# Turning attention outputs into rows and logits: three fp32r terms instead of f32 matmuls

## The edit

The outputs are no longer copied as f32. ScalarE writes them rounded to fp32r (`o_hi`), VectorE subtracts that from PSUM (`o_lo`, the new `cut_o`), and GpSimd splits `iw` once into `iw_hi` and, for the logit columns, `iw_lo`. A turn is then three fp32r matmuls a block: `o_hi` with all of `iw_hi` (146 columns, one of them padding), `o_hi` with `iw_lo` (18 columns), `o_lo` with `iw_hi` (146 columns). The past outputs of the next step wait for the subtraction instead of the copy. The last step keeps its f32 matmuls. Some semaphores are merged.

```diff
+RW = P + NL + 1
-            o_t = sb("o_t", [P, 2, HC * P], at=att)
+            o_t = sb("o_t", [P, HC * P], at=att)
+            o_hi = sb("o_hi", [P, 2, HC * P], F32R, at=att)
+            o_lo = sb("o_lo", [P, 2, HC * P], F32R, at=att)
+            iw_hi = sb("iw_hi", [P, HP, RW], F32R, at=att)
+            iw_lo = sb("iw_lo", [P, HP, RW - P], F32R, at=att)
...
+            pool.wait_ge(wr_in, 32)
+            nc.gpsimd.tensor_copy(iw_hi[:, :, RW - 1], zero[:, 0:HP])
+            nc.gpsimd.tensor_copy(iw_lo[:, :, NL], zero[:, 0:HP])
+            nc.gpsimd.tensor_copy(iw_hi[:, :, 0:P + NL], iw[:]).then_inc(iw_cut, 1)
+            pool.wait_ge(iw_cut, 1)
+            nc.gpsimd.tensor_tensor(iw_lo[:, :, 0:NL], iw[:, :, P:], iw_hi[:, :, P:P + NL].bitcast(F32), ALU.subtract).then_inc(iw_cut, 1)
...
             def copy_o(n):
                 act.wait_ge(o_done, n + 1)
-                nc.scalar.copy(o_t[:, n % 2, :], ps_o[:, 0:HC * P]).then_inc(o_copied, 1)
+                nc.scalar.copy(o_hi[:, n % 2, :], ps_o[:, 0:HC * P]).then_inc(o_copied, 1)
...
+            def cut_o(n):
+
+                dve.wait_ge(o_copied, n + 1)
+                nc.vector.tensor_tensor(o_lo[:, n % 2, :], ps_o[:, 0:HC * P], o_hi[:, n % 2, :].bitcast(F32),
+                                        ALU.subtract).then_inc(o_cut, 1)
...
             for n in range(STEPS):
                 decay_q(n)
+                if n >= 2:
+                    cut_o(n - 2)
                 mask(n)
                 states(n, chain)
...
+            cut_o(STEPS - 2)
...
                 if n >= 1:
-                    pe.wait_ge(o_copied, n)
+                    pe.wait_ge(o_cut, n)
...
             def turn_rows(n):
 
-                pe.wait_ge(o_copied, n + 1)
+                hp = n % HP
+                pe.wait_ge(o_cut, n + 1)
...
                 for c in range(HC):
-                    last = pe.matmul(ps_r[:, c * (P + NL):(c + 1) * (P + NL)], o_t[:, n % 2, c * P:(c + 1) * P], iw[:, n % HP, :],
-                                     start=True, stop=True)
+                    cols, at = slice(c * P, (c + 1) * P), c * RW
+                    pe.matmul(ps_r[:, at:at + RW], o_hi[:, n % 2, cols], iw_hi[:, hp, :], start=True, stop=False)
+                    pe.matmul(ps_r[:, at + P:at + RW], o_hi[:, n % 2, cols], iw_lo[:, hp, :], start=False, stop=False, skip_group_check=True)
+                    last = pe.matmul(ps_r[:, at:at + RW], o_lo[:, n % 2, cols], iw_hi[:, hp, :], start=False, stop=True)
                 last.then_inc(rows_done, 1)
```

More of the change, by code:

```diff
@@ L264, in program @@
         wr_in = sem("wr_in")
-        ident_in = sem("ident_in")
-        cap_in = sem("cap_in")
         zeros_set = sem("zeros_set")
@@ L281, in program @@
         o_copied = sem("o_copied")
+        o_cut = sem("o_cut")
+        iw_cut = sem("iw_cut")
         rows_done = sem("rows_done")
@@ L471, in _ @@
                     sp.dma_start(iw[:, :, P:], w_route.rearrange("(h p) n -> p h n", p=P)).then_inc(wr_in, 16)
-                    sp.dma_start(iw[:, :, 0:P], repeat(consts[:, _COLS["ident"][0]:], 1, HP)).then_inc(ident_in, 16)
+                    sp.dma_start(iw[:, :, 0:P], repeat(consts[:, _COLS["ident"][0]:], 1, HP)).then_inc(wr_in, 16)
             load_table(HP)
             sp.dma_start(small[:], consts[:, NTABLE:NTABLE + NSMALL]).then_inc(small_in, 16)
-            sp.dma_start(cap_i[:], capacity.partition_broadcast(P)).then_inc(cap_in, 16)
+            sp.dma_start(cap_i[:], capacity.partition_broadcast(P)).then_inc(small_in, 16)
             for n in range(STEPS // 2 + 1):
@@ L526, in _ @@
             pool.dma_start(x[N:N + 1, 0:DM], zero[0:1, 0:DM]).then_inc(zero_row, 16)
+            pool.wait_ge(wr_in, 32)
[4 more added lines that the diff above has]
+            nc.gpsimd.tensor_tensor(iw_lo[:, :, 0:NL], iw[:, :, P:], iw_hi[:, :, P:P + NL].bitcast(F32), ALU.subtract).then_inc(iw_cut, 1)
             pool.wait_ge(table_in[HP], 16)
-            pool.wait_ge(small_in, 16)
-            pool.wait_ge(cap_in, 16)
+            pool.wait_ge(small_in, 32)
             nc.gpsimd.tensor_copy(before_b[:], const("before"))
@@ L664, in copy_last_o @@
             def copy_last_o():
-                n = STEPS - 1
                 for c in range(HC):
                     act.wait_ge(o_done, STEPS + c)
-                    nc.scalar.copy(o_t[:, n % 2, c * P:(c + 1) * P], last_out(c)).then_inc(o_copied, 1)
+                    nc.scalar.copy(o_t[:, c * P:(c + 1) * P], last_out(c)).then_inc(o_copied, 1)
             def copy_o(n):
                 act.wait_ge(o_done, n + 1)
-                nc.scalar.copy(o_t[:, n % 2, :], ps_o[:, 0:HC * P]).then_inc(o_copied, 1)
+                nc.scalar.copy(o_hi[:, n % 2, :], ps_o[:, 0:HC * P]).then_inc(o_copied, 1)
             def copy_rows(n):
                 b, half, hp, k = n // (2 * HP), n % (2 * HP) // HP, n % HP, n // HP
-                both = ps_r[:, 0:HC * (P + NL)].rearrange("p (c w) -> p c w", c=HC)
+                both = ps_r[:, 0:HC * RW].rearrange("p (c w) -> p c w", c=HC)
                 act.wait_ge(rows_done, n + 1)
@@ L684, in copy_rows @@
                 else:
-                    nc.scalar.copy(lg_parts[:, k % 2, hp], both[:, :, P:]).then_inc(parts_copied, 1)
+                    nc.scalar.copy(lg_parts[:, k % 2, hp], both[:, :, P:P + NL]).then_inc(parts_copied, 1)
                 act.wait_ge(rows_stored[2 * half + hp // 2], b * 16 + 16)
@@ L898, in add_last_part @@
             def add_last_part(k):
-                both = ps_r[:, 0:HC * (P + NL)].rearrange("p (c w) -> p c w", c=HC)
+                both = ps_r[:, 0:HC * RW].rearrange("p (c w) -> p c w", c=HC)
                 dve.wait_ge(rows_done, STEPS)
-                nc.vector.tensor_tensor(logits[:, k * HC:(k + 1) * HC, 0:NL], logits[:, k * HC:(k + 1) * HC, 0:NL], both[:, :, P:],
+                nc.vector.tensor_tensor(logits[:, k * HC:(k + 1) * HC, 0:NL], logits[:, k * HC:(k + 1) * HC, 0:NL], both[:, :, P:P + NL],
                                         ALU.add).then_inc(logits_copied, 1)
@@ L1355, in last_turn_rows @@
                     pe.wait_ge(o_copied, n + c + 1)
-                    last = pe.matmul(ps_r[:, c * (P + NL):(c + 1) * (P + NL)], o_t[:, n % 2, c * P:(c + 1) * P], iw[:, n % HP, :],
+                    last = pe.matmul(ps_r[:, c * RW:c * RW + P + NL], o_t[:, c * P:(c + 1) * P], iw[:, n % HP, :],
                                      start=True, stop=True)
@@ L1382, in turn_rows @@
             def turn_rows(n):
-                pe.wait_ge(o_copied, n + 1)
+                hp = n % HP
+                pe.wait_ge(o_cut, n + 1)
                 if n == 0:
-                    pe.wait_ge(wr_in, 16)
-                    pe.wait_ge(ident_in, 16)
+                    pe.wait_ge(iw_cut, 2)
                 else:
@@ L1430, in _ @@
                     turn_w()
+                if s == 2:
+                    pe.wait_ge(wr_in, 32)
                 if 2 <= s <= STEPS:
```

## The computation

```python
# attention: B=2, H=8, S=768, D=64
state = gamma * state + k_t (x) v_t
y_t = scale * q_t @ state
x = y.transpose(0, 2, 1, 3).reshape(1536, 512)
# layer 1: tokens with x @ w_skip > 0 go to expert argmax(x @ w_gate)
#          x + gate_w * (relu(x @ w1[e]) @ w2[e])
# layer 2: capacity 384 per expert
#          gate_w * (relu(x @ w1[e]) @ w2[e]), zero for dropped tokens
```

## The kernel as it stood

| what | value |
|---|---|
| median of three runs | 389.05 us |
| profiled execution | 389.41 us |
| its span | 387.6 us |
| TensorE (PE) busy | 375.0 us, 97% |
| weight loads (PEld) busy | 340.0 us, 88% |
| VectorE (DVE) busy | 267.3 us, 69% |
| ScalarE (ACT) busy | 171.2 us, 44% |
| granted TensorE clock | 1.0 of full speed throughout |

### Its profile

How to read it: one execution, slowest core, us unless ns; L and a number is a source line. 1 busy time by engine, 2 the same in 40 slices (tenths; PEclk the granted TensorE clock), 3 DMA queues, 4 the chain that set the end, 5 groups by cost and what they waited for, 6 DMA issues and landing times.

```text
span 387.6 us, 7552 instructions
## 1 busy us (share of the span) xinstructions
PE 375.0 (97%) x2864; PEld 340.0 (88%) x2864; DVE 267.3 (69%) x518; ACT 171.2 (44%) x218; POOL 99.6 (26%) x82
## 2 busy tenths in 40 slices
PE   4999999999999999999999999999999999999994
PEld 3888888788899899989989989989989899898983
DVE  2877778574999899999786748564484636647350
ACT  2344543515335424543442556545444655446410
POOL 1020000230432234142606888603022130020202
PEclk9999999999999999999999999999999999999999
DMA  7999999289999999999802289977566466330100
GB/s 272 355 378 381 340 340 324 60 279 413 390 387 390 391 372 381 340 335 340 326 1 88 82 293 306 346 276 272 179 241 248 155 261 207 141 137 0 54 0 36
DMA packets 56675, 98.04 MB, mean 253 GB/s; under 512 B 8628, under 2 KB 20788, under 8 KB 56512
## 3 DMA queue, kind: packets, MB, share of 16 engines
q1 hardware_dynamic: 46480, 82.90, 60.2%
q0 software_dynamic: 5088, 11.05, 8.5%
q10 hardware_dynamic: 5072, 3.61, 3.1%
HBM read 89.58 MB, written 12.68 MB: 264 GB/s over the span
## 4 chain that ended last, share of the span: by engine, by line
PE 94%; ACT 1%; DMA 1%; issue 1%; DVE 1%; POOL 0%; SPq 0%; ACTq 0%; DVEq 0%; POOLq 0%
PE ps_h L1487 40%; PE ps_y L1522 31%; PE ps_s L1323 4%; PE ps_u L1335 3%; PE ps_o L1378 3%; PE ps_r L1391 3%; PE ps_y L1534 3%; PE ps_t L1456 3%; PE ps_o L1370 2%; DMA table<-in_consts 1%; PE ps_h L1311 1%; PE ps_e L1447 1%; ACT w_hi L752 0%; POOL out L586 0%; PE ps_t L1574 0%
## 5 line engine op out<-in xcount | busy, mean ns | idle before, releaser
L1023 DVE TENSOR_TENSOR w_lo<-raw,w_hi 128x2048 fp32r<-128x2048 f32 x48 | 109.4, 2289 | 22.1 <-ACT w_hi L752 21.6
L752 ACT CAST w_hi<-raw 128x2048 fp32r<-128x2048 f32 x48 | 90.6, 1902 | 7.6 <-PE ps_y L1522 6.0
L1487 PE MATMUL ps_h<-x_f,raw 128*128 128x128 f32 x768 | 88.9, 276 | 0.8 <-ACT x_f L757 0.8
L1487 PEld LDWEIGHTS ps_h<-x_f,raw 128*128 128x128 f32 x768 | 87.9, 192 | 1.9 <-issue 1.0
L1522 PE MATMUL ps_y<-w_hi,h_hi 128*128 128x512 f32 x176 | 71.4, 406 | 0.0
L1034 DVE SCALAR_TENSOR_TENSOR h_lo<-ps_h,h_hi 128x512 fp32r<-128x512 f32 x48 | 33.2, 691 | 55.3 <-ACT h_hi L761 55.1
L761 ACT ACTIVATE h_hi<-ps_h 128x512 fp32r<-128x512 f32 x48 | 28.7, 598 | 93.0 <-PE ps_h L1487 93.0
L1522 PE MATMUL ps_y<-w_hi,h_lo 128*128 128x512 f32 x176 | 69.0, 392 | 0.0
L1522 PE MATMUL ps_y<-w_lo,h_hi 128*128 128x512 f32 x176 | 68.7, 390 | 0.0
L542 POOL DMA_INDIRECT xg<-x_rows,slot_id x22 | 32.1, 1457 | 132.1 <-DVE slot_id L982 58.4
L1522 PEld LDWEIGHTS ps_y<-w_hi,h_lo 128*128 128x128 f32 x176 | 33.0, 188 | 7.3
(11 more groups left out here) (198 smaller groups left out, 413.0 us busy)
## 6 DMA issues: line engine op xcount, KB each, us to landing
raw<-in_moe_w SPq DMA_DIRECT2D x64, 1024.0 KB, 7.6
q_t<-in_q_cols SPq DMA_DIRECT2D x16, 192.0 KB, 6.1
k_t<-in_k_cols SPq DMA_DIRECT2D x16, 192.0 KB, 6.2
x_rows<-rows ACTq DMA_DIRECT2D x8, 384.0 KB, 5.0
k_in<-in_k_rows SPq DMA_DIRECT2D x15, 192.0 KB, 6.3
v_in<-in_v_rows SPq DMA_DIRECT2D x15, 192.0 KB, 6.4
w_wide<-w_next SPq DMA_DIRECT2D x1, 2048.0 KB, 15.7
table<-in_consts SPq DMA_DIRECT2D x3, 192.0 KB, 5.1
```

Source lines behind the costliest of these rows:

```text
L752: nc.scalar.copy(w_hi[c], raw[:, 4 * job.par + c, :]).then_inc(hi_done[c], 1)
L1023: nc.vector.tensor_tensor(w_lo[c], raw[:, 4 * job.par + c, :], w_hi[c].bitcast(F32), ALU.subtract).then_inc(lo_done[c], 1)
L1487: last = pe.matmul(dst, wt[:, kk * QF + fb * P:kk * QF + (fb + 1) * P], xt[:, kk, :], start=(kk == 0 and z == 0), stop=(kk == KD - 1 and z ...
```

## A guess before measuring

The prediction took TensorE to bound the attention stage, its chain running without a gap. It added 4.1 us for the turning matmuls and about 1 us for VectorE's subtraction to 389.05 us, giving 394.2 us, range 390.0 to 399.5 us.

## Measured

The kernel now needs 1.6% more time.

The kernel after takes 395.28 us (394.98 to 395.76, five runs) against 389.05 us before: a ratio of 1.0158, with a 95% interval of 1.0141 to 1.0174, so 6.2 us slower. The profiled execution took 395.63 us.

A forecast was written before the change was run, and what follows sets the result against it.

The forecast's parts named there:

- The price of a matmul, read from the loads: TensorE's turns in attention: about 0.112 us per fp32r matmul whatever its columns; nine 1.01 against 0.74 us, +4.1 us in 15 steps.
- The other side: TensorE's turns: loads hide, columns alone set the pitch, nine matmuls take about 0.5 us; about 386.8 us, chance of faster 0.17.
- The second rival: TensorE's turns: narrow fp32r matmuls stream as slowly as f32 ones, time above 400 us; no separate chance given.
- The subtraction on VectorE: 384 columns a step, estimated 0.56 us, behind q's decay and ScalarE's copy; adds about 1 us at attention's last two steps.
- the scores and updates of the next step cover the subtraction in steady state: Attention before the last two steps: about 1.5 to 1.7 us of TensorE work is enough to cover the subtraction.
- The sum: Whole kernel: 389.05 + 4.1 for the matmuls + 1 for the subtraction = 394.2 us, all on the path.

## Looking back

### Why the prediction was right

**The main cause.** The change replaced six recorded f32 matmuls a step, 0.74 us, by nine fp32r matmuls of at most 146 columns, 0.96 us, and in a row of them each takes as long as the load of its 128 weight columns, 0.11 us, whatever its own width. In the kernel after the loads start 0.11 us apart throughout a turn. With the 18-column matmul of each block left out the kernel was 5.2 us faster (387.78 against 392.96 us), 0.115 us for each of 45; with that matmul widened to 146 columns it stayed where it was (393.13 us). The nine matmuls alone, without the subtraction on VectorE, made the kernel 3.9 us slower (392.96 against 389.06 us). The other cause is the new subtraction on VectorE: alone it made the kernel 3.2 us slower (392.28 us). The timed runs do not rank the two; the traces put 3.3 us to the matmuls and some 2.3 us to the subtraction (below).

That the 0.11 us is the weight load, and not a price of any matmul, is read from rows and not from a run that changed the weights of the turn. In the kernel before, twelve matmuls with bf16 weights of the same 128 columns take 0.47 us in the chain, 0.039 us each; and twelve with four-byte weights of 64 columns take 0.81 us, 0.067 us each (what else sets the pace of those was not tried):

```profile
42.51 0.81 PE ps_o L1378 x12
...
73.40 0.47 PE ps_e L1447 x12
```

The Trainium skill, "TensorE: Matmul & The Clock Gate", section "LDWEIGHTS (loading the stationary operand)", gives the load of P columns as P / 1.2 ns, thus 107 ns for 128 as an estimate by that page. The trace agrees for the four-byte weights of the turn, 0.11 us from load to load; the bf16 loads of 128 columns, a twelfth of 0.47 us apart, do not follow it.

**The price of a matmul, read from the loads: right.** The prediction took the load's time per column from two groups of the kernel before (191 ns for 128 columns, 136 ns for 64, so 0.86 ns a column and 110 ns for 128) and held that only a matmul as long hides it. That floor is what the runs show. It expected 0.27 us more a step; the round of TensorE, from scores to scores, grew by 0.22 us (3.95 against 3.73 us): the first of the nine takes 0.07 us in the chain and not 0.11 us. That makes 3.3 us in 15 steps by the trace, 3.9 us by the timed runs, against 4.1 us predicted.

**The other side: it did not come.** If columns alone had set the pitch, about 0.07 us for 146, the change would have gained. The fp32r matmuls of 256 columns that this rested on follow each other at 0.120 us, and there the column time and the load time lie too close together to tell which of the two binds. The matmul of 18 columns tells it. The second rival, that narrow fp32r matmuls stream as slowly as f32 ones, to above 400 us, did not come either: the kernel took 395.28 us, and 128 more columns in a third of the matmuls moved the time by 0.2 us where they were tried.

**The subtraction on VectorE: right in kind, too small.** The prediction added about 1 us, for the last two steps. With the subtraction and its waits kept and the f32 matmuls put back the kernel was 3.2 us slower (392.28 us; interval 2.0 to 4.3 us). In the traces TensorE's wait at the end of attention grew from 0.5 us to 1.6 us in the kernel after (1.8 us with the f32 matmuls): the subtraction stands in VectorE's queue behind the routing of the first nine blocks, and then behind ScalarE's store issue and copy. The step that was mis-sized is that the scores and updates of the next step cover the subtraction in steady state: in three of the rounds the issue of a store (0.37 us) goes ahead of the copy on ScalarE, the subtraction ends late, and the past outputs need about 0.2 us more.

**The sum.** The total predicted, 394.2 us, lies 1.1 us under the measured 395.28 us, and that it lies so near is in part luck: by the traces two errors cancel in part. The last turn of attention starts 6.1 us later in the kernel after (75.46 against 69.32 us). Of that 3.3 us are the fifteen turns, where 4.1 us were predicted; 0.5 us lie in the first rounds, which go at half pace for longer in that execution (below); the 2.3 us left fall to the subtraction (some 2.2 us of it were counted piece by piece in the kernel with the f32 matmuls put back), where about 1 us was predicted. The parts timed alone add up to 7.1 us and the change costs 6.2 us, a difference within the intervals of the two, about 1 us each way. The wait ahead of the last step but one is also shorter in the kernel after (0.55 us) than with f32 matmuls (0.77 us); why was not tried.

What stays open is the 0.5 us of the first rounds: no run was made on that.

### What to carry to other kernels

In a row of matmuls each one with four-byte weights of 128 columns costs at least the 0.11 us of its weight load, so a split into terms is counted in loads and not in columns: three fp32r terms of 146 columns or fewer (0.33 us a block) lose against one f32 matmul, recorded as two (0.25 us). At 512 columns, in the second layer, fp32r matmuls follow each other at 5.47/24 = 0.228 us, twice the load; no run compares the split with f32 there. A narrow correction term costs as much as a wide one as long as both are shorter than the load. A new elementwise step between a copy and the next writer of the same PSUM bank is priced from that writer's wait in the rounds where the two engines have other work queued ahead, and not from the mean round.

### What the runs showed that was not expected

The first rounds of attention run at about half pace, twelve score matmuls (as recorded) in 1.58 us and later in 0.87 us, while the granted clock reads 1.00 of full speed in the profile, before and behind the change of pace. It comes at a different time in each profiled execution: the first twelve scores at 0.87 us start at 12.49 us in the kernel without the subtraction, at 13.49 us in the kernel before and at 14.03 us in the kernel after, though nothing of the change runs on TensorE ahead of them, and TensorE had been busy without a gap since 7.03, 7.44 and 7.13 us. Between the traces of before and after that is 0.5 us of the 6.2 us. It may be a part of the spread among runs of one kernel (0.5 to 3.9 us): the profiled execution with the earliest change is also the fastest of its four runs (391.84 against 392.86 to 393.09 us). That is one case, and what sets the moment was not tried.
